# A sparse expert stage in items of 256 tokens: one short item run as a half, and nine operations for a root

## The edit

1. **At most one half item.** Of the experts whose last item has at most 128 tokens, the one with the highest item number is picked, and that item is moved to the end of the order (`picked`, `at`, `natural`, `order`). It is run with 128 tokens: up products of 128 columns, one half of the down products, no transposes behind it. `over_tiles` has a body for whole items and one for the lone item. The two engine counts `n_whole` and `n_lone` are read from `tile_counts`.
2. **Item 0 is gathered before that.** `order_0` holds the two columns of item 0; gather(0) starts from it, the other 29 small operations of VectorE run behind it. VectorE's w1_lo of quarters 1 to 3, and the odds' subtraction (`lg`), move behind the split of item 0's tokens. TensorE turns item 0 before it waits for `experts_ready`.
3. **Pieces.** Items 0 to 9 prepare one piece each, item 10 two (pieces 10 and 11); the loop runs to item 9, and items 10 and 11 are written out.
4. **Roots in nine operations.** `NEWTON` = 3, three operations each, with -mean / 2 formed once.
5. **First block, first part.** VectorE makes `xn_hi` of part 0 of block 0 itself. In each block's f = 0, the products go part by part through gate and value, instead of all of the gate first.

```diff
-NEWTON = 4
+NEWTON = 3
-        def over_tiles(eng, body, n):
-
-            body(0, True)
-            with eng.Fori(1, FULL) as j:
-                body(j, True)
+        def over_tiles(eng, whole_tile, lone_tile, n_whole, n_lone):
+
+            whole_tile(0, (0,))
+            with eng.Fori(1, FULL - 2) as j:
+                whole_tile(j, (j,))
+            whole_tile(FULL - 2, (FULL - 2, FULL - 1))
 
             def rest(j):
-                with eng.If(j < n):
-                    body(j, False)
+                with eng.If(j < n_whole):
+                    whole_tile(j, ())
                     if j + 1 < NTE:
                         rest(j + 1)
 
-            rest(FULL)
+            rest(FULL - 1)
+            with eng.If(n_lone > 0):
+                lone_tile(n_whole)
...
+            def lone_tile(j):
+
+                hidden(j, slice(0, P))
+                leave_out(j, 0)
+                wait(act, ye_ready, SUB * j + 1)
+                act.sem_inc(ye_ready, 1)
...
-            for k in range(KD):
+            act.wait_ge(xn_high, 1)
+            for k in range(1, KD):
                 block_high(0, k)
...
+            then(v.scalar_tensor_tensor(spare[:], tiles[:], -float(TE), count[:], ALU.mult, ALU.add))
+            then(v.tensor_scalar(short[:], spare[:], -float(P), None, ALU.is_le))
+            then(v.scalar_tensor_tensor(key[:], tiles_upto[:], -1.0, short[:], ALU.add, ALU.mult))
             dve.wait_ge(ids_ps, 1)
 
             then(v.tensor_scalar(tile_n[:], ps_id[:, 0, :], -float(P), float(NO_TOKEN), ALU.mult, ALU.add))
-            v.tensor_tensor(order[:], tile_n[:], ps_id[:, 1, :], ALU.add).then_inc(order_ready, 1)
+            v.tensor_tensor(order_0[:], tile_n[:, 0:SUB], ps_id[:, 1, 0:SUB], ALU.add).then_inc(order_ready, 1)
+            v.tensor_tensor(order_f[:], tile_n[:], ps_id[:, 1, :], ALU.add)
+            then(v.tensor_reduce(picked[:], key[:], AX_X, ALU.max))
...
-            for q in range(EQ):
+            def first_low(q):
                 dve.wait_ge(w_high, q + 1)
                 low_piece(w1_lo[:, q].rearrange("p k n -> p (k n)"), w1_hi[:, q].rearrange("p k n -> p (k n)"), q)
+
+            first_low(0)
             tile_low(0)
-
+            for q in range(1, EQ):
+                first_low(q)
+            v.tensor_tensor(lg[:], lg[:], top[:].unsqueeze(2).to_broadcast([P, NT, E]), ALU.subtract).then_inc(odds_ready, 1)
+
+            dve.wait_ge(experts_ready, 1)
+            n_whole, n_lone = counts(dve)
...
                 wait(dve, newton, at + 1)
-                v.tensor_tensor(correction[:], correction[:], mean[:], ALU.mult).then_inc(newton, 1)
+                v.tensor_tensor(correction[:], correction[:], less_half[:], ALU.mult).then_inc(newton, 1)
                 wait(dve, newton, at + 2)
-                v.tensor_scalar(correction[:], correction[:], -0.5, 1.5, ALU.mult, ALU.add).then_inc(newton, 1)
-                wait(dve, newton, at + 3)
-                v.tensor_tensor(scale[:], scale[:], correction[:], ALU.mult).then_inc(scale_ready, 1)
+                v.scalar_tensor_tensor(scale[:], correction[:], 1.5, scale[:], ALU.add, ALU.mult).then_inc(scale_ready, 1)
...
             normalise(0)
+            dve.wait_ge(xn_ps, 1)
+            v.tensor_scalar(xn_hi[:, 0, :], ps_xn(0, 0), rms_gain[:, 0:1], None, ALU.mult).then_inc(xn_high, 1)
             for k in range(KD):
                 block_low(0, k)
...
+            def lone_tile(j):
+                up(j, slice(0, P))
+                down(j, 0)
...
+            def turns(f):
+
+                if f:
+                    return [(n, k) for n in range(2) for k in range(KD)]
+                return [(n, k) for k in range(KD) for n in range(2)]
```

More of the change, by code:

```diff
@@ L463, in _, with load @@
                 sp.wait_ge(x_st[p], 16 * NT // 2)
-            def load(w, j, n):
+            def load(w, j, before):
                 def work():
@@ L585, in gather @@
                 wait(pool, xg_ps, j)
+                where = order_0 if j == 0 else order
                 for s in range(SUB):
@@ L1030, in _ @@
[L1030 to L1035 removed]
+            then(v.tensor_scalar(tile_expert[:], done_n[:], float(E - 1), None, ALU.min))
@@ L1328, in tile @@
                 for s in range(SUB):
[L1329 to L1340 removed]
+                    down(j, s)
+            def lone_tile(j):
+                up(j, slice(0, P))
+                down(j, 0)
+            over_tiles(pe, tile, lone_tile, n_whole, n_lone)
+            n_tiles = pe.value_load(tile_counts[0:1, 2:3], min_val=FULL, max_val=NTE)
             def turn_block(i, k):
```

220 lines of the change are left out of this document (140 added, 80 removed).

## What the kernel has to compute

```python
# B, H, S, D = 4, 8, 768, 48; N = B * S = 3072 tokens of 384; E = 8, F = 1024; d_ff = 1536
for t in range(S):
    cur = np.einsum('bhd,bhe->bhde', u[None] * kt, vt)
    y[:, :, t] = np.einsum('bhd,bhde->bhe', rt, state + cur)
    state = w[None, :, :, None] * state + np.einsum('bhd,bhe->bhde', kt, vt)
x = y.transpose(0, 2, 1, 3).reshape(N, 384)

logits = x @ w_gate + modality_bias[modality_id]        # modality_id is 0 or 1, bias ~ 0.5 * randn
e_idx = np.argmax(logits, axis=1)
gate_w = softmax(logits)[np.arange(N), e_idx]
for e in range(E):
    mask = e_idx == e
    x_out[mask] = gate_w[mask, None] * (np.maximum(x[mask] @ w1[e], 0.0) @ w2[e])

rms = np.sqrt(np.mean(x_out * x_out, axis=-1, keepdims=True) + 1e-06)
xn = x_out / rms * rms_g
out = (silu(xn @ w_gate2) * (xn @ w_val) @ w_out)
```

## Baseline

| | |
|---|---|
| median of 3 runs | 846.85 us (844.86 to 848.08) |
| profiled execution | 846.57 us, of which the span from first to last instruction is 844.4 |
| TensorE busy | 820.2 us, 97% |
| VectorE, ScalarE, POOL busy | 340.3, 301.6 and 151.2 us: 40%, 36%, 18% |
| longest wait in sum | VectorE for ScalarE's silu, 281.3 us, 72 times |
| mean granted clock of TensorE | 0.994 of full |
| stages | attention and routing to 155 us, expert items to 384.5, dense layer to the end |

### Profiler output for the unedited kernel

One profiled execution on the slowest core, in us unless ns is written; L12 is line 12 of the kernel. 1 busy time (PEld: TensorE's weight loads), 2 busy tenths in 40 slices (PEclk: granted clock), 3 DMA queues, 4 the chain that ended last, 5 costly groups with the idle time before them and its releaser, 6 DMA issues.

```text
span 844.4 us, 14912 instructions
## 1 busy us (share of the span) xinstructions
PE 820.2 (97%) x5277; PEld 747.6 (89%) x5277; DVE 340.3 (40%) x661; ACT 301.6 (36%) x741; POOL 151.2 (18%) x146
## 2 busy tenths in 40 slices
PE   7999996999999999998999999999999999999998
PEld 6888884799999999997889889988988998898888
DVE  6999997632326323233340243034114403521320
ACT  6887883333336333333231222022212302221220
POOL 5988651322112222120000000000000000000000
PEclk9999998999999999999999999999999999999999
DMA  8888742422244222111000100200010010000000
GB/s 261 268 259 255 257 128 94 153 74 86 88 140 147 75 85 93 49 58 42 1 1 29 47 0 11 66 0 0 19 56 0 9 47 19 0 19 19 1 1 37
DMA packets 29035, 63.15 MB, mean 75 GB/s; under 512 B 4787, under 2 KB 17359, under 8 KB 28993
## 3 DMA queue, kind: packets, MB, share of 16 engines
q1 hardware_dynamic: 24224, 52.71, 19.6%
q0 software_dynamic: 3584, 9.46, 3.4%
q10 hardware_dynamic: 1184, 0.45, 0.2%
HBM read 49.62 MB, written 14.56 MB: 76 GB/s over the span
## 4 chain that ended last, share of the span: by engine, by line
PE 82%; DVE 2%; issue 0%; ACT 0%
PE bank L1306 79%; PE bank L1299 1%; PE bank L1349 1%; PE bank L1265 1%; DVE row_hot L1017 1%; DVE col_hot L1014 0%; PE bank L1201 0%; DVE xn_lo L1135 0%; DVE xg_lo L1042 0%; ACT xn_hi L787 0%; DVE place L1004 0%; ACT xg_hi L726 0%; PE bank L1286 0%; ACT o_sb L812 0%; DVE chosen L888 0%
## 5 line engine op out<-in xcount | busy, mean ns | idle before, releaser
L1306 PE MATMUL bank<-xn_hi,ffn_hi 128*128 128x512 f32 x432 | 168.9, 391 | 2.9 <-DVE xn_lo L1135 2.9
L1306 PE MATMUL bank<-xn_hi,ffn_lo 128*128 128x512 f32 x432 | 168.6, 390 | 0.0
L1306 PE MATMUL bank<-xn_lo,ffn_hi 128*128 128x512 f32 x432 | 168.6, 390 | 0.0
L1154 DVE TENSOR_TENSOR prod<-silu,bank 128x512 f32<-128x512 f32 x72 | 49.5, 687 | 281.3 <-ACT silu L800 281.3
L800 ACT ACTIVATE silu<-bank 128x512 f32<-128x512 f32 x72 | 43.1, 598 | 221.1 <-PE bank L1306 221.1
L1306 PEld LDWEIGHTS bank<-xn_hi,ffn_hi 128*128 128x128 f32 x432 | 81.5, 189 | 19.9 <-issue 3.1
L1306 PE MATMUL bank<-ffn_hi,hh 128*128 128x384 f32 x288 | 97.1, 337 | 0.0
L1306 PEld LDWEIGHTS bank<-xn_hi,ffn_lo 128*128 128x128 f32 x432 | 81.4, 188 | 17.0
L1306 PEld LDWEIGHTS bank<-xn_lo,ffn_hi 128*128 128x128 f32 x432 | 81.5, 189 | 16.8
L1306 PE MATMUL bank<-ffn_hi,hl 128*128 128x384 f32 x288 | 96.3, 335 | 0.0
L1306 PE MATMUL bank<-ffn_lo,hh 128*128 128x384 f32 x288 | 96.3, 334 | 0.0
(11 more groups left out here) (164 smaller groups left out, 1284.4 us busy)
## 6 DMA issues: line engine op xcount, KB each, us to landing
rk_in<-rk_t SPq DMA_DIRECT2D x24, 448.0 KB, 4.3
rkn_in<-rk_n SPq DMA_DIRECT2D x24, 384.0 KB, 4.7
ffn_raw<-ffn_w SPq DMA_DIRECT2D x12, 576.0 KB, 3.8
w_raw<-w SPq DMA_DIRECT2D x16, 384.0 KB, 4.3
y_in<-y_tok SPq DMA_DIRECT2D x6, 770.0 KB, 4.5
v_in<-v_n SPq DMA_DIRECT2D x24, 192.0 KB, 4.0
x_tok<-x_sb SPq DMA_DIRECT2D x24, 192.0 KB, 2.3
out<-o_sb SPq DMA_DIRECT2D x24, 192.0 KB, 1.9
```

Source lines behind the costliest of these rows:

```text
L1154: v.tensor_tensor(prod[f % 2][:], silu[f % 2][:], ps_v[f % 2], ALU.mult).then_inc(prod_ready, 1)
L1306: last = pe.matmul(dst, left[a], right[b2], start=first and n == 0, stop=end and n == 2)
```

## Timing with the edit

The kernel now needs 0.83% less time.

| | before | after |
|---|---|---|
| median of the runs | 846.27 us (844.86 to 848.08, 4 runs) | 839.28 us (838.49 to 840.49, 4 runs) |
| profiled execution, span | 846.57, 844.4 us | 840.49, 838.6 us |
| TensorE busy, mean granted clock | 97%, 0.994 | 97%, 0.992 |

The ratio is 0.9917, with a 95% interval from 0.9894 to 0.9941: faster, by 7.0 us of the 8.1 that were forecast. The 839.28 lies in the range given, 0.9 above the predicted 838.4.

What follows compares the result with a forecast made beforehand. TensorE, busy 97% of the span, was taken as the bound. Half item and gap -7.3, clock -1.5, stall in item 0 +0.4, jump +0.24: -8.1 us on 846.57, so 838.4 us, range 834.8 to 841.8.

Steps and rivals of the forecast that it cites:

- The half item: Last item of the expert stage: 72 up products at 0.110 us, 24 down products; from 17.63 to 12.09 us.
- The way to the dense layer: From the half item's start to the first dense product: 15.0 us, before 22.27; 7.3 us gained, 5.5 in the item.
- The clock at the dense entry: TensorE's granted clock at the dense layer's start stays at 1.00 where it had fallen to 0.50; 1.5 us gained.
- The rival in which it falls again: The clock falls in the new gap ahead of the dense layer too: 839.9 us, chance 0.15.
- Code and jumps: TensorE's jump over seven unused item copies ahead of the half item: 0.24 us lost, as at its old place.
- a hole in the code: Rival: TensorE waits 2.0 us for code, or item 0's stall is 1.5 and more; 840 to 841.5 us, chance 0.12.
- The head: Work up to and in item 0: the moved table operations are hidden by the gather, except for a 0.4 us stall.
- A stall of 0.4 us: In item 0, TensorE waits for w2's last h_lo, ready at 168.15, wanted at 167.75; between 0 and 1.5 us.
- Item 10's doubled piece: ScalarE waits for a second load in item 10; evictions end near 352, needed at 358.56, so it costs 0.
- no shortening: Rival: routing differs from that computed, the last item stays 17.63 us and only the gap shrinks; 843.3 us, chance 0.06.

Runs made afterwards that it cites:

- Root of 16 operations: The changed kernel with the old root, four refinements of four operations, put back; 841.58 us in one run.
- second trace: Unedited kernels run and profiled again: the changed kernel, 839.86 us; the kernel before, 845.98 us.
- short code: The changed kernel with the nested item copies ending at item 12, so one unused copy is skipped and not seven; 838.28 us, ratio 0.9894 to the kernel before.
- loop: The changed kernel with items 11 and on in a loop with a register as its end, instead of nested copies; 838.60 us, ratio 0.9890 to the kernel before.
- no half: The changed kernel with the threshold set so that no half item is ever taken, 13 whole items; 849.26 us, ratio 1.0027 to the kernel before.

## Review

### Why the prediction was right, and where it was not

**The half item: right.** 0.110 per up product was forecast, 0.111 to 0.112 measured; the down side's 24 take what was said. The Trainium skill (TensorE: Matmul & The Clock Gate, "Back-to-back issue gap") and its 81 ns do not hold for these products: 0.11 at both 128 and 64 columns. The prediction went by the rows instead.

**The way to the dense layer: right.** From the first product of the half item to the first dense one 15.0 was forecast, 14.93 is measured in three of the traces. The terms inside it are right within 0.2: mean at 9.05 behind the first product for 9.05, the root's end at 11.42 for 11.6, the normalising's at 12.83 for 13.05, xn_hi from 13.25 for 13.35, and 0.75 long for 0.69. "Root of 16 operations" shows that a longer root delays the product one for one.

**The clock at the dense entry: right.** 1.00 in all traces of the change, and 1.46 us back for 1.5 forecast. The rival in which it falls again had no case.

**Code and jumps: wrong, by 0.3 to 0.8 us.** "I take 0.24 lost", from TensorE's jump at the old place, failed as the step: "issue" was 1.00, 0.70 and 0.58. The 0.24 is not what the jump costs, but what of it showed behind the queue. The jump itself takes 3.45 us in the kernel before (3.36 in its second trace) and 3.79, 3.49 and 3.37 in the change; the 48 queued products hide 3.3 of it at both places. What was left out is the half item's own branch with its register instructions, 0.5, and that the jump varies by some 0.5. The rival "a hole in the code" had put it at 2.0; the truth lies between the forecast and that rival.

With code under the branches cut to one copy, or with none to jump over, the hole is gone. The Trainium skill (Runtime: NRT & Kernel Launch, "Instruction fetch mechanics") says that a taken branch out of the fetched pages forces a fetch, and these two runs agree. That TensorE's queue hides most of it was right (3.3 of 3.3 to 3.85 us); taking what shows as a fixed 0.24 was not. ScalarE's 4.26 for an expected 2.02 has the same cause, since the short code and the loop have 0.99 in its place. It cost nothing: ScalarE had caught up by the last quarter's h_hi at 377.97.

**The head: wrong, by 0.4 us the other way.** "A stall of 0.4 us" in item 0 did not come. w2's first w_lo starts 161.48 - 155.26 = 6.22 us behind the up side's start, and 6.23 in the second trace, where 162.2 - 155.12 = 7.1 was forecast. The term mis-sized is the two table loads at 0.9:

```profile
158.05 0.35 DVE L1125 TENSOR_TENSOR lg<-lg,top 128x192 f32<-128x192 f32 x1
158.32 0.24 DVE L1131 TENSOR_SCALAR turn_n<-const,at_col 128x40 f32<-128x40 f32 x1
```

In the program the loads stand between these two rows of VectorE's timeline, whose starts are 0.27 apart: nothing of them is seen. Their own rows, by line, say why:

```profile
L356 DVEq TENSOR_LOAD <-tile_counts x1: 549/549/549, 154.8 to 154.8; - x1
L357 DVEq TENSOR_LOAD <-tile_counts x1: 313/313/313, 155.7 to 155.7; - x1
```

VectorE's sequencer ran them from 154.8 to 156.3, while VectorE itself was busy with xg_lo and w1_lo. The Trainium skill (DMA: Bandwidth & Descriptors, "Latency and other measured facts") gives a `tensor_load` some 600 ns at least, so 1.2 for the two, as an estimate; here they took 0.55 and 0.31, beside the engine's own work. In the second trace the last h_lo is ready at 166.60 and wanted at 163.98 + 3.13 = 167.11, so half a us is to spare. With 0.9 for the loads it would have been 0.4 late, just the stall of the forecast.

**Item 10's doubled piece: right.** ScalarE waits 5.37 us for the load, its evictions end at 352.9 where 352 was forecast, and the down side of item 11, which needs them, starts at 360.28. It cost nothing.

**The clock in item 0: not in the forecast.** It fell in the profiled execution of the change, by 1.49 us. It falls in some executions of this code and not in others, and I had taken the 8.90 of the one trace of before for a constant. That the median still came within 0.9 of the forecast is in part luck, as it holds executions with the fall and without.

**The rival "no shortening" was mis-sized.** It was put at 843.3, in the 6 percent for another routing. The "no half" run is this case as far as the code goes, and took 849.26: I had charged one jump at 0.24, and with the second jump TensorE stands 3.60 us and VectorE 3.36. Without the jumps it is 843.63. So where no half item is found, the change's kernel is a little slower than the one before, by 0.27%, and not 3 us faster. The medians divide the change like this: what it does besides the half item, in code without far jumps, gives 847.66 - 843.63 = 4.0 (2.5 on the way from T to the product, 22.27 - 19.79, and 1.5 of the clock); its far jumps, with no half item taken, take 5.6 back; taking the half item gives 849.26 less some 839.2 (the three medians of the change), 10, of which 5.0 is the shorter item itself and the rest that the dense layer is no longer behind the long holes.

The clock in item 0, +1.5 in some runs, and the larger hole, +0.5, less the 0.4 that did not come, are of the size of the 0.9 by which the median lies over the forecast; they are not told apart further.

### What to carry to other kernels

A jump over much unused code has a price that no row of busy time names: 0.45 us over one copy here, 3.3 to 3.85 over six or seven on TensorE's sequencer, of which its queue hid 3.3. Look for "issue" ahead of the first instruction behind each branch, and at the branches' own rows, on every engine, and measure the path that your inputs do *not* take too. Where several copies of a body serve only to cover a count known late, one copy in a loop over that count took the stop away on TensorE and ScalarE alike. When the last item of a stage is shortened, ask at once which chain off the path comes next; here it was the root, and shortening both together was worth 1.4 us more than the item alone.

### What was not expected of the hardware

- With two jumps in a row TensorE stood 3.60 and VectorE 3.36 us, where the single ones show as 0.16 to 1.06 on TensorE's chain. VectorE's stop is its first jump (2.79, the second 0.15). TensorE's comes behind both, 2.5 us in which its sequencer has no row. Why VectorE's same jump is hardly seen in the kernel before, and what fills TensorE's 2.5, stays open.
- The granted clock fell to 0.50 inside an unbroken run of 64-column matmuls, for some 10 us, in the one run that had them; with 128 columns it did not, in any of the traces.
- VectorE's two table loads, 0.55 and 0.31 us, took none of its time: its sequencer ran them beside the work ahead of them.
- Whether item 0's clock falls differs between executions of one program, and is worth 1.5 us, a fifth of what the change gives. In the five traces in which it fell TensorE had waited 0.34 to 0.57 us for the gather, in the seven others 0.26 or less; that this is the cause isn't shown.
